# The bonus terms r u k of a recurrent attention are multiplied by VectorE in front of their sums, in place of GpSimd

## What was changed

The two multiplications leave `pool_round`, with the semaphore that announced them, and go in front of the sum in `bonus`, on VectorE. They wait for the loads of `nrk` and `u`, as before; they no longer wait for the middle state.

```diff
         def bonus(m):
-            e.wait_ge(pool_ruk, m + 1)
+            e.wait_ge(rk_in, 16 * (m + 1))
             if m:
                 e.wait_ge(act_dg, 2 * m)
+            else:
+                e.wait_ge(u_in, 16)
+            ruk = nrk[:, 0]
+            ln.inc(nc.vector.tensor_tensor(ruk, ruk, ub[:].unsqueeze(2).to_broadcast([P, 2, GB, PAIRS * D]), ALU.mult))
+            ln.wait()
+            ruk = ruk.rearrange("t o b c -> t (o b c)")
+            ln.inc(nc.vector.tensor_tensor(ruk, nrk[:, 1].rearrange("t o b c -> t (o b c)"), ruk, ALU.mult))
+            ln.wait()
             nc.vector.tensor_reduce(coef[:], ...)
...
     def pool_round(e, lp, n, g, slot):
-        def bonus_terms(m):
-            e.wait_ge(rk_in, 16 * (m + 1))
-            ruk = nrk[:, 0]
-            lp.inc(nc.gpsimd.tensor_tensor(ruk, ruk, ub[:].unsqueeze(2).to_broadcast([P, 2, GB, PAIRS * D]), ALU.mult))
-            lp.wait()
-            ruk = ruk.rearrange("t o b c -> t (o b c)")
-            nc.gpsimd.tensor_tensor(ruk, nrk[:, 1].rearrange("t o b c -> t (o b c)"), ruk, ALU.mult).then_inc(pool_ruk, 1)
-
-        if slot < 0:
-            bonus_terms(0)
-        elif slot == 2 and n >= NG:
+        if slot == 2 and n >= NG:
...
-        elif slot == 5 and n + 1 < ROUNDS:
-            e.wait_ge(dve_mid, n + 1)
-            bonus_terms(n + 1)
...
         nc.gpsimd.tensor_copy(mask[:], mtmp[:, :, 0]).then_inc(setup_pool, 1)
-        pool.wait_ge(u_in, 16)
-        pool_round(pool, lp, 0, 0, -1)
```

More of the change, by code:

```diff
@@ L231, in program @@
     pool_link = sem("pool_link")
-    pool_ruk, pool_lo, pool_dec = (
-        sem("pool_" + x) for x in ("ruk", "lo", "dec"))
+    pool_lo, pool_dec = (
+        sem("pool_" + x) for x in ("lo", "dec"))
     HEAD = ((0, D), (HALF, HALF + D))
```

## The program it belongs to

```python
for t in range(S):
    cur = np.einsum('bhd,bhe->bhde', u[None] * kt, vt)
    y[:, :, t] = np.einsum('bhd,bhde->bhe', rt, state + cur)
    state = wt[:, :, :, None] * state + np.einsum('bhd,bhe->bhde', kt, vt)
...
a = x @ w1; b = x @ w2; h = a * b @ w3; x = h @ w_out     # d_ff 1024
h = x @ w_in; g = h * np.clip(h + 3, 0, 6) / 6; out = g @ w_out2   # d_ff 2048
```

## Baseline

| what | value |
|---|---|
| time, median of 3 runs | 906.02 us (905.77 to 906.89) |
| the profiled execution's own time, and its span | 910.09 us, 908.0 us |
| TensorE busy (matmul) | 854.1 us, 94% |
| VectorE busy | 528.5 us, 58% |
| ScalarE busy | 340.4 us, 37% |
| GpSimd busy | 121.7 us, 13%, in 89 instructions |
| mean granted TensorE clock | 0.975 |

### Profiler output for the unedited kernel

The page is one execution under the profiler, slowest core; times in us unless marked ns, Lnnn a source line. Parts: engine busy times, 40 slices in busy tenths (PEclk is TensorE's granted clock), DMA queues, the critical chain, the costliest instruction groups (busy, mean ns, idle before and its releaser), DMA issues.

```text
span 908.0 us, 19368 instructions
## 1 busy us (share of the span) xinstructions
PE 854.1 (94%) x8368; PEld 716.4 (79%) x8368; DVE 528.5 (58%) x647; ACT 340.4 (37%) x662; POOL 121.7 (13%) x89
## 2 busy tenths in 40 slices
PE   3678799999999999999999999999999999999998
PEld 1345587778787778778788899899999989999997
DVE  4588888888988988977144543333343333433333
ACT  1424425335345335345144533332332333333332
POOL 1110133142243242342100000000000000000000
PEclk9888899999999999999999999999999999999999
DMA  8923413404403403400400200000000100000000
GB/s 266 301 101 73 112 38 75 112 27 88 112 26 89 112 26 88 112 25 2 175 1 20 86 1 1 35 1 1 35 1 1 36 1 1 35 0 0 35 0 35
DMA packets 15374, 51.81 MB, mean 57 GB/s; under 512 B 1840, under 2 KB 7984, under 8 KB 13312
## 3 DMA queue, kind: packets, MB, share of 16 engines
q1 hardware_dynamic: 15232, 50.47, 19.8%
q0 software_dynamic: 64, 0.20, 0.2%
HBM read 45.94 MB, written 4.72 MB: 56 GB/s over the span
## 4 chain that ended last, share of the span: by engine, by line
PE 81%; DVE 11%; issue 3%; DMA 2%; ACT 1%; SPq 1%; POOL 0%; DVEq 0%; ACTq 0%; POOLq 0%
PE bank L856 22%; PE bank L647 19%; PE HB L876 11%; PE bank L660 9%; PE bank L876 5%; PE PT L876 5%; DVE X L463 3%; DVE T L467 3%; PE HB L285 2%; DMA w12raw<-in_w 2%; PE HB L304 1%; PE HB L293 1%; PE bank L732 1%; DVE rec L527 1%; PE PT L341 1%
## 5 line engine op out<-in xcount | busy, mean ns | idle before, releaser
L1066 DVE SCALAR_TENSOR_TENSOR graw<-gt,bank 128x512 f32<-128x512 f32 x95 | 65.3, 687 | 180.0 <-ACT gt L967 180.0
L967 ACT ACTIVATE gt<-bank 128x512 f32<-128x512 f32 x95 | 56.9, 599 | 188.3 <-PE bank L856 188.3
L647 PE MATMUL bank<-xh,w12l 128*128 128x512 f32 x288 | 116.0, 403 | 0.0
L647 PE MATMUL bank<-xh,w12h 128*128 128x512 f32 x288 | 115.4, 401 | 0.0
L647 PE MATMUL bank<-xl,w12h 128*128 128x512 f32 x288 | 115.2, 400 | 0.0
L856 PE MATMUL bank<-zh,wil 128*128 128x512 f32 x288 | 114.0, 396 | 0.0
L856 PE MATMUL bank<-zl,wih 128*128 128x512 f32 x288 | 113.7, 395 | 0.0
L856 PE MATMUL bank<-zh,wih 128*128 128x512 f32 x288 | 111.9, 389 | 0.0
L1068 DVE TENSOR_TENSOR gl<-graw,gh 128x512 fp32r<-128x512 f32 x95 | 65.7, 692 | 66.3 <-ACT gh L971 66.3
L971 ACT ACTIVATE gh<-graw 128x512 fp32r<-128x512 f32 x95 | 60.0, 632 | 72.0 <-DVE graw L1066 72.0
L463 DVE TENSOR_TENSOR X<-X,T 128x1024 f32<-128x1024 f32 x60 | 82.2, 1369 | 2.5
(11 more groups left out here) (121 smaller groups left out, 1594.7 us busy)
## 6 DMA issues: line engine op xcount, KB each, us to landing
nrk<-in_rk SPq DMA_DIRECT2D x12, 768.0 KB, 6.6
X<-in_rkT SPq DMA_DIRECT2D x20, 384.0 KB, 6.6
nv<-in_vp SPq DMA_DIRECT2D x12, 512.0 KB, 3.8
out_y<-osb SPq DMA_DIRECT2D x24, 192.0 KB, 1.9
W<-in_wT SPq DMA_DIRECT2D x22, 192.0 KB, 3.4
w<-in_w3T SPq DMA_DIRECT2D x8, 512.0 KB, 12.8
w12raw<-in_w SPq DMA_DIRECT2D x3, 1024.0 KB, 19.4
wiraw<-in_w_in SPq DMA_DIRECT2D x1, 3072.0 KB, 10.0
```

The source lines that it names most:

```text
L647: last = nc.tensor.matmul((pa if kind == "a" else pb)[:, :], lhs, (xh, xl, xh)[part][par][:, kk, :], start=(i == 0), stop=(i == UP // 2 - 1))
L967: nc.scalar.activation(gt[:], hb[f % 2][:, :], ACT.Relu, bias=3.0).then_inc(act_t, 1)
L1066: nc.vector.scalar_tensor_tensor(graw[:], gt[:], 6.0, hb[f % 2][:, :], ALU.min, ALU.mult).then_inc(dve_g, 1)
```

## Timing with the edit

Run time went up by 1.4%.

| | before | after |
|---|---|---|
| time, median of 4 runs | 906.2 us (905.77 to 906.89) | 919.85 us (915.52 to 920.48) |
| ratio after / before | | 1.014, 95% interval 1.0107 to 1.0172 |
| profiled execution: own time, span | 910.09, 908.0 us | 920.48, 918.7 us |
| mean granted TensorE clock | 0.975 | 0.974 |

A forecast was written before the change was run, and what follows sets the result against it. Up to 145 us the chain was taken to run mostly through VectorE, behind that TensorE bounds. -2 us at the first tile's start and about -1 more up to 145 us gave -2.5 to -3: 903.3 us, range 900.3 to 906.5.

The forecast's parts named there:

- VectorE would gain 1.0 us a round: VectorE, each round: two added multiplications cost 2.0 us with gaps, 3.0 come back at the next round's first two products.
- the relief and its size: VectorE's first two products of the next round: with GpSimd no longer multiplying, 3.0 us come back in 11 rounds.
- the price of an instruction: Each added 128x768 multiplication on VectorE takes about 0.96 us, 2.0 for two with the gaps, in 12 rounds.
- what comes between the products and the sum moves up by 3: VectorE, each round: everything from its first two products up to the bonus sum comes 3 us earlier.
- that behind 145 us VectorE's time would hardly count, as TensorE bounds: From about 145 to 410 us VectorE's time counts only where TensorE waits for it; perhaps a wait or two shrinks.
- -2 us forecast: Set-up: two reliefs of 3.0 us, less the payments that count, make -2 us when the first tile starts.
- The first round's 2.0 us: First round: no product to win, so 2.0 us are paid in front of its sum at 38 us.
- the two reliefs of 3.0 us in set-up: The two set-up rounds give back 3.0 us each; one payment falls into VectorE's wait for ScalarE's weight copy.
- The other side as the prediction saw it: Products stay slow from strided inputs; 2.0 us on early VectorE stretches and later waits add some 8: 914 us; slower 0.13.

## Review

### Why the prediction was wrong

The prediction held that VectorE would gain 1.0 us a round: it pays 2.0 for the two multiplications and wins back 3.0, since its first two products of the next round no longer run beside GpSimd's multiplications. From this, 903.3 us were forecast. The kernel took 919.85, from 906.2.

**The main cause: the place of the multiplications in VectorE's order.** VectorE multiplies the two up-projections, `a` and `b`, of the first feed-forward layer into `ab`. Two of these products stand at the ends of slots 5 and 7 of a round. The first waits for TensorE's `b`; the second, split by ScalarE and GpSimd into a high and a low part (`abh`, `abl`), releases TensorE's next down-projection. The multiplications came between the two and lengthened that stretch from 7.88 to 9.87 us. With the same multiplications on VectorE, but done in slot 5, ahead of the first `ab`, and for the first round during set-up, the kernel took 903.11 us (ratio to before 0.996, interval 0.9944 to 0.9976). The work was the same; between the medians lie some 16 us. A part of them goes with the clock that TensorE was granted: at an equal mean clock of 0.981 the change took 915.52 us (one run) and the kernel with the multiplications early 903.45 to 904.90 (four runs), so at least 10.6 us hang on the place alone. Whether the lower clock of the changed kernel's other runs comes of its longer waits is not shown.

**Right: the relief and its size**, the 3.0 us that VectorE wins back a round. Its first two products of the next round fell from 2.22 and 1.92 us to 0.69 and 0.42. The Trainium skill, page "SBUF — State Buffer", section "Summary: rules for kernel authors", says that when VectorE has two SBUF inputs while GpSimd's instruction reads SBUF, the one that comes second is blocked entirely until the first has finished. The trace agrees to within 0.14 us: before, the two products began while a multiplication of GpSimd ran and ended 0.56 and 0.28 us behind it (for one, 192.52 + 2.22 = 194.74, against 191.89 + 2.29 = 194.18), where alone they take 0.69 and 0.42.

**Right: the price of an instruction.** The two multiplications took 0.95 and 0.96 us on VectorE, against an estimate of 0.96.

**Wrong: "what comes between the products and the sum moves up by 3".** This is the step that failed: the 3.0 us won at the two products were to bring forward all that follows, up to the bonus sum. In the rounds beside the feed-forward layer the first `ab` stands between products and sum and waits for TensorE: VectorE's waits for `b` grew from 10.3 to 27.4 us (112 to 412 us of the span). Of the some 26 us that the nine rounds there won, 17.1 became waiting, and everything behind, the multiplications included, was timed from TensorE's `b`. The prediction netted a gain on one side of a wait against a cost on the other. That VectorE's queue is strictly in order, as the Trainium skill, page "Perfetto Trace Analysis", section "Tensor Engine Instruction (MATMUL, LD_WEIGHTS)", remarks, fits: nothing behind the waiting `ab` started.

**Wrong: that behind 145 us VectorE's time would hardly count, as TensorE bounds.** Already in the kernel before, the chain that ended last ran through VectorE from 259.2 to 282.6 us without a break, from a middle state to the second scores. And in every second round the slack from `ab` to the down-projection was under 2 us: TensorE waited for `abl` 0.8 us in all before, 4.8 us after. With the two multiplications added on VectorE and GpSimd still multiplying, the kernel took 929.43 us: 22.3 us over the 907.08 of the kernel before beside it, for 22.9 us of added work. With them left out everywhere it took 900.51 us: the relief of 33 us (3.0 in 11 rounds) was worth 6.6. Price and relief per us differ by about a factor of five, by the intervals at least four. Price and relief together, 22.3 less 6.6, make 15.7 us, near the 13.65 by which the change was slower.

**Wrong in set-up: -2 us forecast, +2.5 measured** at the second scores of the third round (109.0 to 111.5 us). The first round's 2.0 us were paid as forecast: doing its multiplications earlier was worth 2.03 us. Of the two reliefs of 3.0 us in set-up, the second was lost: VectorE's timeline after shows it waiting 1.99 and 2.21 us for ScalarE's copies behind the products of the next round, where before it had not waited. About 1.7 us of this are no part of the mechanism: the second copy waited for TensorE, whose granted clock in that execution was 0.76 and 0.81 of full speed from 92 to 100 us, against 1.00 before. Without them the set-up would stand at about +0.8 (an estimate), still on the wrong side.

**The other side as the prediction saw it**, 914 us because the products would stay slow for a reason of their own, had the direction but not the mechanism: the products became fast.

**Still open:** of 10.7 us between the two profiled executions, 8.2 are assigned (set-up 2.5, with 1.7 of lower clock in it; waits for `abl` 4.0; lower clock behind set-up 1.7). The rest was not followed further, nor the 3 us by which the medians differ more than the two traces. Nor was it tried to let the multiplications follow the second `ab` in slot 7, which would tell the share of `abl` from that of the scores.

### What to carry to other kernels

Cut an engine's queue at the instructions that wait for another engine, and balance gain and cost inside each piece: time won ahead of a wait is lost in it as far as the wait grows, and time added behind it is paid, here nearly in full. Work that moves to a busy engine belongs in front of its next wait, not where its result is used. An engine busy 90% of a stage is not proof that the others have slack; the length of the stretch from one handover to the next against what the bound engine allows for it is.

### What the runs showed of the hardware

GpSimd was slowed as well, but less: its multiplications took 2.29 and 2.15 us beside VectorE's instructions, 1.80 and 1.81 in the first round with VectorE all but idle. So GpSimd lost 0.3 to 0.5 us each, VectorE 1.5. The two engines took turns. VectorE's `dec` stood ahead of its two products:

```profile
191.50 0.98 DVE L506 TENSOR_TENSOR dec<-mid,T 128x512 f32<-128x512 f32 x1
```

GpSimd's first multiplication began at 191.89 while `dec` ran, VectorE's first product at 192.52 while that multiplication ran, GpSimd's second at 194.26 while that product ran, and VectorE's second product at 194.77 while that one ran. If each starts its work only when the other's instruction ends (192.48, 194.18, 194.74, 196.41) and then takes its time alone, the four end at 194.28, 194.87, 196.55 and 196.83 us; the trace has 194.18, 194.74, 196.41 and 196.69, each 0.10 to 0.14 us sooner.

TensorE's clock falls in some rounds and not in others of the same kernel. After (window, length, TensorE busy and instructions, granted clock, then DMA):

```profile
164.00:168.00 4.00, 2.72 (x19) 0.72 0.30 90
168.00:172.00 4.00, 4.00 (x16) 0.85 0.11 45
200.00:204.00 4.00, 2.20 (x70) 0.92 0.05 12
204.00:208.00 4.00, 4.00 (x13) 0.66 0.33 123
340.00:344.00 4.00, 2.25 (x36) 0.91 0.15 29
344.00:348.00 4.00, 4.00 (x13) 0.66 0.27 107
```

and before:

```profile
160.00:164.00 4.00, 2.46 (x55) 0.83 0.18 40
164.00:168.00 4.00, 4.00 (x14) 0.74 0.26 97
332.00:336.00 4.00, 2.71 (x15) 0.67 0.31 90
336.00:340.00 4.00, 4.00 (x18) 0.91 0.12 47
```

Each follows the attention output of a round, where TensorE was busy only 2.2 to 2.7 of 4 us; then the clock is at 1.2 instead of 2.4 GHz for about 3.4 us, which loses 1.7 (4 us times 0.28 + 0.15 missing). Between 145 and 430 us the kernel before had two such stretches, the one after three. Other rounds have the same gap and keep the full clock, as this one after, with 1.00 in the 4 us behind it too:

```profile
236.00:240.00 4.00, 2.58 (x99) 1.00 0.16 29
```

What decides between the two is not shown.
